# One chunk's down-sweep and first products moved from the opening into the first dense block, a 14-slot period there, and the experts' low parts subtracted from PSUM

**Profiler page.** How to read it: one execution, slowest core, us unless ns; L and a number is a source line. 1 busy time by engine, 2 the same in 40 slices (tenths; PEclk the granted TensorE clock), 3 DMA queues, 4 the chain that set the end, 5 groups by cost and what they waited for, 6 DMA issues and landing times. The chain is left out here.

```text
span 1680.6 us, 48665 instructions
## 1 busy us (share of the span) xinstructions
PE 1599.5 (95%) x20022; PEld 1528.4 (91%) x20022; DVE 1115.2 (66%) x2391; ACT 775.2 (46%) x1556; POOL 121.5 (7%) x215
## 2 busy tenths in 40 slices
PE   4778999999999999999999999999999999999998
PEld 3556899999999999999999999999999999999998
DVE  7887868768768668578668577577677686622221
ACT  5765555544444544534535444444444444432232
POOL 2111001001001001011001010010010010000000
PEclk8988999999999999999999999999999999999999
DMA  8897899777757866767757767677667667578866
GB/s 287 275 373 267 299 333 357 270 220 226 251 164 234 276 194 203 253 202 237 255 163 255 224 214 243 198 225 258 205 224 235 209 220 227 165 225 266 254 223 194
DMA packets 176250, 403.52 MB, mean 240 GB/s; under 512 B 31648, under 2 KB 65440, under 8 KB 176032
## 3 DMA queue, kind: packets, MB, share of 16 engines
q1 hardware_dynamic: 176032, 400.42, 73.6%
HBM read 357.88 MB, written 42.47 MB: 238 GB/s over the span
## 5 line engine op out<-in xcount | busy, mean ns | idle before, releaser
L1037 PE MATMUL ops<-wb,hid 128*128 128x384 f32 x3456 | 666.4, 339 | 6.2 <-DMA wb<-split 4.2
L1037 PEld LDWEIGHTS ops<-wb,hid 128*128 128x128 f32 x3456 | 597.9, 188 | 13.2 <-DMA wb<-split 5.8
L885 DVE TENSOR_TENSOR hid<-act_t,hid 128x384 fp32r<-128x384 f32 x384 | 213.4, 556 | 361.1 <-ACT act_t L577 241.6
L1025 PE MATMUL hps<-xt,wa 128*128 128x384 f32 x2304 | 440.5, 336 | 1.7 <-DMA wa<-split 1.7
L1025 PEld LDWEIGHTS hps<-xt,wa 128*128 128x128 f32 x2304 | 403.1, 188 | 3.0 <-DMA wa<-split 2.0
L577 ACT ACTIVATE hid<-hps 128x384 fp32r<-128x384 f32 x256 | 125.6, 491 | 503.8 <-PE hps L1025 503.7
L921 PEld LDWEIGHTS sc<-qx,K 64*64 64x64 f32 x9984 | 164.8, 140 | 71.2 <-issue 58.7
L1025 PE MATMUL hps<-x2t,wa 128*128 128x384 f32 x1152 | 217.7, 335 | 5.8 <-issue 4.2
L921 PE MATMUL sc<-qx,K 64*64 64x32 f32 (+1 forms) x9984 | 177.2, 224 | 41.6 <-issue 24.8
L1025 PEld LDWEIGHTS hps<-x2t,wa 128*128 128x128 f32 x1152 | 200.2, 188 | 8.7 <-issue 8.7
L579 ACT ACTIVATE hid<-hps 128x384 fp32r<-128x384 f32 x128 | 62.8, 491 | 201.8 <-PE hps L1025 200.9
(11 more groups left out here) (108 smaller groups left out, 1287.3 us busy)
## 6 DMA issues: line engine op xcount, KB each, us to landing
wa<-split SPq DMA_DIRECT2D x384, 384.0 KB, 4.0
wb<-split SPq DMA_DIRECT2D x384, 384.0 KB, 3.8
split<-w_split SPq DMA_DIRECT2D x33, 768.0 KB, 6.0
ins<-heads_in SPq DMA_DIRECT2D x48, 512.0 KB, 6.4
split<-hid SPq DMA_DIRECT2D x15, 768.0 KB, 6.6
w_raw<-w SPq DMA_DIRECT2D x34, 192.0 KB, 5.8
act_t<-w SPq DMA_DIRECT2D x30, 192.0 KB, 6.2
vd<-values SPq DMA_DIRECT2D x24, 192.0 KB
```

Of the source, the lines that this page charges most:

```text
L885: dve.tensor_tensor(h[:, 1], act_t[:, j % RG], h[:, 0].bitcast(F32), ALU.subtract).then_inc(h_lo, 1)
L1025: mm = pe.matmul(hps[:, j % 2, 0:TB], w[:, a, k], x[:, c, k], start=(k + a + c == 0), stop=(k == KT_ - 1 and a == 1))
L1037: mm = pe.matmul(ops[:, t, 0:DM], hid[:, j % RH, a, t * C:(t + 1) * C], wb[:, j % RB, c], start=first and a + c == 0, stop=last and a == 1)
```

**Old kernel.**

| | before |
|---|---|
| time, median of 3 runs | 1678.42 us (1677.82 to 1679.35) |
| profiled execution, own time | 1682.34 us |
| profiled execution, span | 1680.6 us |
| granted TensorE clock, mean | 0.987 |
| TensorE matmul busy | 1599.5 us (95%) |
| VectorE busy | 1115.2 us (66%) |
| ScalarE busy | 775.2 us (46%) |
| GpSimd busy | 121.5 us (7%) |
| DMA moved | 403.52 MB, 240 GB/s |

**Reference program.**

```python
def _attn_ref(q, k, v, a_re, a_im):
    mag = np.sqrt(a_re * a_re + a_im * a_im)
    scale = np.minimum(mag, 0.999) / (mag + 1e-06)
    a_re_n, a_im_n = (a_re * scale, a_im * scale)
    for t in range(S):                       # B, H, S, D = 4, 8, 768, 48
        ar, ai = (a_re_n[:, :, t, :, None], a_im_n[:, :, t, :, None])
        new_re = ar * S_re - ai * S_im
        new_im = ar * S_im + ai * S_re
        S_re, S_im = (new_re + np.einsum('bhd,bhe->bhde', k[:, :, t], v[:, :, t]), new_im)
        y[:, :, t] = np.einsum('bhd,bhde->bhe', q[:, :, t], S_re)
    return y

def _moe_ref(x, domain_probs, w1, w2):       # N, D, E, F = 3072, 384, 4, 1024
    p = domain_probs / (domain_probs.sum(-1, keepdims=True) + 1e-09)
    for e in range(E):
        out += p[:, e:e + 1] * (np.maximum(x @ w1[e], 0.0) @ w2[e])
    return out

def _moe2_ref(x, w_in, w_out):               # d_model, d_ff = 384, 2048
    h = x @ w_in
    return np.maximum(0.01 * h, h) @ w_out
```

**Modification.** Four things are edited.

1. The third chunk of the opening gets tables of its own (`DVE_LAST`, `ACT_LAST`). The up-sweep of the fourth chunk stays in them, behind the third chunk's own steps; the down-sweep, Q and K, m0, q0, k0, x1 and x2 are put into the first five or six slots of the first dense block (`DVE_HEAD`, `ACT_HEAD`).
2. The chunks of the first dense block begin at slots 5, 19 and 33, with tables for 14 slots (`PE_OPEN`, `ACT_OPEN`, `DVE_OPEN`).
3. For the experts' slots ScalarE writes only the high part of the ReLU; VectorE takes the low part as max(h, 0) minus the high part, straight from PSUM. TensorE, before it writes that PSUM buffer again, waits for VectorE's low part instead of ScalarE's second activation.
4. The first dense slot is computed ahead of the scores, no longer behind them.

```diff
+PE_OPEN = {1: ["s1", "s2"], 5: ["s3", "s4"], 8: ["s5", "s6"], 9: ["s7"], 10: ["t"], 11: ["z"], 13: ["x"]}
+ACT_OPEN = {1: ["x3", "k1"], 2: ["x4", "k2"], 4: ["n2"], 5: ["x5", "k3", "n3"], 6: ["x6", "k4"], 7: ["n4"],
+            8: ["x7", "k5"], 9: ["k6", "o"], 10: ["t"], 11: ["c"], 12: ["+x1"], 13: ["y", "s", "+k0", "+x2", "+n1"]}
+DVE_OPEN = {1: ["q1"], 2: ["k1", "q2", "k2", "m1", "m2"], 3: ["+n1"], 4: ["q3"], 5: ["+n2"],
+            6: ["k3", "q4", "k4", "m3"], 7: ["m4", "q5", "+n3"], 8: ["+n4", "+u0", "+u1", "+u2"],
+            9: ["k5", "q6", "k6", "m5", "m6"], 10: ["+u3", "+u4", "+u5", "+d6", "+d5", "+d4", "+d3", "+d2"],
+            11: ["+d1", "+d0"], 12: ["+w", "+m0"], 13: ["s", "+q0", "+k0", "y"]}
+OPEN_AT = (5, 19, 33)
+ACT_LAST = {0: ["k1"], 2: ["x3"], 3: ["n2"], 4: ["k2", "x4"], 5: ["k3", "x5", "n3"], 6: ["x6"], 7: ["k4", "n4"],
+            8: ["x7", "k5"], 10: ["k6", "o"], 11: ["t"], 12: ["c"], 14: ["y", "s"], 15: ["+n1"]}
+DVE_LAST = {0: ["q1"], 1: ["k1", "+n1"], 3: ["q2", "m1", "m2"], 4: ["k2", "q3", "+n2"], 5: ["k3", "q4"],
+            6: ["m3", "m4", "+n3"], 7: ["k4", "q5"], 8: ["k5", "q6"], 9: ["m5", "m6"],
+            10: ["k6", "+n4", "+u0", "+u1", "+u2", "+u3", "+u4", "+u5"], 13: ["s"], 14: ["y"]}
+DVE_HEAD = {0: ["d6", "d5", "d4", "d3", "d2"], 1: ["d1"], 2: ["d0"], 3: ["w"], 4: ["q0", "k0", "m0"]}
+ACT_HEAD = {4: ["x1"], 5: ["k0", "x2"]}
...
+def steps_at(att, moe, j, steady, first, last, opening, head):
+    if not att:
+        return []
+    if not moe:
+        table = last if j // SLC == CT - 1 else first
+        return [(att[0], j // SLC, what) for what in table.get(j % SLC, [])]
+    if isinstance(moe[0], int) and moe == (0, 0):
+        steps = [(att[0], CT, what) for what in head.get(j, [])]
+        for k, at in enumerate(OPEN_AT):
+            steps += [(att[0], CT + k, what) for what in opening.get(j - at, [])]
+        return steps
+    return [(att[0], att[1] * CT + j // SLC, what) for what in steady.get(j % SLC, [])]
...
                         gate(hid[:, j % RH, 0], j)
-                        act.wait_ge(h_lo, floor(G * SL + j - RG + 1))
-                        gate(act_t[:, j % RG], j)
+                        if j >= J1:
+                            act.wait_ge(h_lo, G * SL + j - RG + 1)
+                            gate(act_t[:, j % RG], j)
...
                 if j < J1:
-                    act.activation(to, h, ACT.Relu).then_inc(h_act, 1)
+                    act.activation(to, h, ACT.Relu).then_inc(h_act, 2)
...
                 dve.wait_ge(h_act, 2 * (G * SL + j + 1))
-                dve.tensor_tensor(h[:, 1], act_t[:, j % RG], h[:, 0].bitcast(F32), ALU.subtract).then_inc(h_lo, 1)
+                if j < J1:
+                    dve.scalar_tensor_tensor(h[:, 1], hps[:, j % 2, 0:TB], 0.0, h[:, 0].bitcast(F32), ALU.max, ALU.subtract)\
+                        .then_inc(h_lo, 1)
+                else:
+                    dve.tensor_tensor(h[:, 1], act_t[:, j % RG], h[:, 0].bitcast(F32), ALU.subtract).then_inc(h_lo, 1)
...
             def turn_y(n):
                 pe.wait_ge(y_cpd, n + 1)
-                if n + 1 < B * CB:
+                if n + 1 < B * CB and n + 1 != CT:
                     pe.wait_ge(masked, (n + 1) * 7 + 1)
...
             def mlp_in(G, j, xpar):
-                pe.wait_ge(h_act, floor(2 * (G * SL + j - 1)))
+                if 2 <= j < J1 + 2:
+                    pe.wait_ge(h_lo, G * SL + j - 1)
+                else:
+                    pe.wait_ge(h_act, floor(2 * (G * SL + j - 1)))
...
-                    elif moe and (j or has_before(G)):
+                    elif moe:
                         mlp_in(G, j, moe[1])
...
-                    elif moe and not j and not has_before(G):
-                        pe.wait_ge(y_evd, CT)
-                        mlp_in(G, j, moe[1])
```

More of the change, by code:

```diff
@@ L67 @@
 LATE_AT = range(LAG, LAG + 2 * (SL - len(EARLY_AT)), 2)
-HEADS_AT = 6
+SP_AT = {0: ["v"], 6: ["h"]}
 STORE_AFTER = 2
@@ L350, in phase @@
                             load_b(0, i)
[L351 to L357, removed]
+                    for b_, c_, what in steps_at(att, moe, j, SP_AT, SP_AT, SP_AT, SP_AT, {}):
+                        if what == "v":
+                            load_values(b_, c_)
+                        elif follower(b_, c_) and follower(*follower(b_, c_)):
+                            load_heads(*follower(*follower(b_, c_)))
                     piece = piece_at(moe, j - (STORE_AFTER if moe else REST_AFTER + 1))
@@ L442, in phase @@
                 for j in range(SL):
-                    for what in POOL_AT.get(j % SLC, []) if att else []:
-                        attend(att[0], att[1] * CT + j // SLC, what)
+                    for step in steps_at(att, moe, j, POOL_AT, POOL_AT, POOL_AT, POOL_AT, {}):
+                        attend(*step)
             for what in ("d", "t"):
@@ L552, in phase @@
                                                ACT.Copy).then_inc(x2_hi, 1)
-                            for what in ACT_AT.get(j % SLC, []) if att else []:
-                                attend(att[0], att[1] * CT + j // SLC, what)
+                            for step in steps_at(att, moe, j, ACT_AT, ACT_FIRST, ACT_LAST, ACT_OPEN, ACT_HEAD):
+                                attend(*step)
                         act.wait_ge(o_done, G * SL + j + 1)
@@ L557, in phase @@
                         gate(hid[:, j % RH, 0], j)
-                        act.wait_ge(h_lo, floor(G * SL + j - RG + 1))
-                        gate(act_t[:, j % RG], j)
-                    if att and not (moe and j == J1):
-                        for what in (ACT_AT if moe else ACT_FIRST).get(j % SLC, []):
-                            attend(att[0], att[1] * CT + j // SLC, what)
+                        if j >= J1:
+                            act.wait_ge(h_lo, G * SL + j - RG + 1)
+                            gate(act_t[:, j % RG], j)
+                    if not (moe and j == J1):
+                        for step in steps_at(att, moe, j, ACT_AT, ACT_FIRST, ACT_LAST, ACT_OPEN, ACT_HEAD):
+                            attend(*step)
                     if not moe and piece_at(moe, j - REST_AFTER) is not None:
@@ L738, in merge @@
                     dve.wait_ge(y_cpd, floor(n))
+                    if n == CT:
+                        dve.wait_ge(y_evd, n)
                 dve.wait_ge(sc_done, n * 8 + s + 1 + (s % 2 if s else 0))
@@ L855, in phase @@
                                               x[:, 0].bitcast(F32), ALU.subtract).then_inc(x2_rdy, 1)
-                    steps = (DVE_AT if moe else DVE_FIRST).get(j % SLC, []) if att else []
-                    for what in steps:
-                        attend(att[0], att[1] * CT + j // SLC, what)
+                    for step in steps_at(att, moe, j, DVE_AT, DVE_FIRST, DVE_LAST, DVE_OPEN, DVE_HEAD):
+                        attend(*step)
                     if moe and piece_at(moe, j - 1) is not None:
@@ L1095, in phase @@
                     G = moe[0] * 2 + moe[1]
-                    if has_before(G):
-                        pe.wait_ge(y_evd, (G + 1) * CT)
+                    pe.wait_ge(y_evd, (G + 1) * CT)
                     pe.wait_ge(w_lo, E_)
@@ L1104, in phase @@
                             mlp_out(G, j - LAG + i)
-                    elif moe and (j or has_before(G)):
+                    elif moe:
                         mlp_in(G, j, moe[1])
-                    steps = (PE_AT if moe else PE_FIRST).get(j % SLC, []) if att else []
+                    steps = steps_at(att, moe, j, PE_AT, PE_FIRST, PE_FIRST, PE_OPEN, {})
                     split_at = 1 if moe and j == J1 else len(steps)
-                    for what in steps[:split_at]:
-                        attend(att[0], att[1] * CT + j // SLC, what)
+                    for step in steps[:split_at]:
+                        attend(*step)
                     if moe and j == J1:
                         transpose_acc(G)
-                        for what in steps[split_at:]:
-                            attend(att[0], att[1] * CT + j // SLC, what)
-                        mlp_in(G, j, moe[1])
-                    elif moe and not j and not has_before(G):
-                        pe.wait_ge(y_evd, CT)
+                        for step in steps[split_at:]:
+                            attend(*step)
                         mlp_in(G, j, moe[1])
```

**Forecast.** The prediction took TensorE to bound the kernel from the first dense block on. It summed 1678.4 - 4 + 2 + 0.5 + 1 = 1677.9 us, less about 1 us for the clock: 1676.9 us, range 1671 to 1684.

**Outcome.** The kernel now needs 0.64% more time.

The changed kernel takes 1690.41 us (median of 4 runs, 1688.36 to 1694.52), the kernel before 1678.88 us beside it: a ratio of 1.0064, 95% interval 1.005 to 1.0078. The change makes the kernel 11.5 us slower, by the medians.

A forecast was written before the change was run, and what follows sets the result against it.

The forecast's parts named there:

- TensorE bounds the kernel from the first dense block on, and the change can bring time only in the opening: From first dense block to end: TensorE busy 185.43 of 189 us in a steady block, so gains lie only in the opening.
- The opening gets about 4 us shorter: End of the opening: three causes of TensorE's waiting and three ScalarE copies go, so the block begins about 4 us earlier.
- The scores move into the block, plus 2 us: First dense block: two levels of scores, 2.77 us of free work before, now come inside and cost about 2 us.
- the wait for weights comes sooner, plus 0.5: Block's begin: the first dense slots run bare, so the 1.7 us wait for weights comes sooner, plus 0.5 us.
- VectorE comes to 85 to 90% in the first block, which should cost TensorE about 1 us: First dense block: the moved sweep and 14-slot period bring VectorE to 85 to 90% busy, costing TensorE about 1 us.
- TensorE's clock may recover about 1 us: Block's begin: TensorE idles less before the block, so its clock may recover about 1 us.
- ScalarE's 256 dropped activations and VectorE's dearer low part are both off the path: Experts' slots: the dropped activations are off the path; VectorE's low part, from about 556 to 610 ns, is hidden.
- The strongest way to a slower kernel: Down-sweep slots with a combine: VectorE frees PSUM late, 0.5 us in 16 chunks, plus 8 us, 1685; chance of slower 0.21.

**Why the prediction was wrong.**

The forecast was 1676.9 us with 1671 to 1684 as its range; the kernel took 1690.41 us against 1678.88 before.

**The main cause.** The first dense block took 213.7 us for 192.7. In its new tables VectorE takes three up-sweep levels of the next chunk, 4.6 us of work, right ahead of the three products and two merges that a chunk's last level of scores waits for. TensorE stood 5.5, 3.4 and 3.0 us for them, 11.9 us where it had been 2.2, and lost 5.1 us more through its clock than in the kernel before, most of it in the stretches behind these waits. With only the order of these steps turned round the kernel took 1679.95 us, level with the kernel before (ratio 1.0000, 0.9987 to 1.0012), and the block 204.4 us. The 11.7 us by which that block is still longer than before are 8.6 us more of TensorE's waits, at several places, and 3.1 us more of its busy time, 2.0 of them the two levels of scores that moved in; a shorter opening and the cheaper low parts make up for them.

**TensorE bounds the kernel from the first dense block on, and the change can bring time only in the opening.** Half right. TensorE does bound it, and this is why each of its waits in the block costs time in full. But the steady blocks had something to give as well: see the low parts.

**The opening gets about 4 us shorter.** The direction was right, the size too small. The first dense matmul came at 154.1 us, where scores had begun at 161.4 and the dense slots at 164.1. In three traces with the old end of the opening the block was entered at 161.4, 159.1 and 160.5 us, in four with the new one at 153.5 to 155.5: about 6 us. The waits that the forecast named for TensorE's transpose of y, 1.77 us, did go. It had no term for the up-sweep, which moved too, from ahead of the last two merges to behind them: the third chunk's last scores came at 136.4 us where they had come at 140.0. No run separates these parts. The same order that helped in the opening, merges ahead of the up-sweep, was missing in the block's tables.

**The scores move into the block, plus 2 us; the wait for weights comes sooner, plus 0.5.** The size of the scores holds, the sign of the term doesn't. Two levels take 2.07 us at full clock inside the block, but they no longer stand ahead of the first dense matmul, where they took 2.7 us (161.38 to 164.08). The forecast took them there as free work while loads arrived, and this is where it counted them once too often: TensorE's waits at the block's begin were 2.3 us in three short waits, where one of 1.7 had been, so only 0.6 us of the 2.7 came back as waiting. Both terms together were worth about nothing, not 2.5 us.

**VectorE comes to 85 to 90% in the first block, which should cost TensorE about 1 us.** This is the step that failed. TensorE waited 14.0 us more in the block: 9.7 of them ahead of the last scores, 2.2 for ScalarE's activations after the switch to the last pair (2.4 against 0.2), the rest in short waits. The forecast priced a load, a share of busy time over a block, and a load says nothing of who waits. VectorE's work in the block did grow, from 145.0 to 159.3 us, but as the block grew too it was 75% busy before and after. With the same tables but 16 slots for each chunk VectorE was busy 71% of the block, and the waits for the merges were still 8.2 us and the time 1693.56 us. What counts is what stands in VectorE's queue between the scores of levels five and six, which TensorE now computes in slot 8 of a chunk, and the merges that level seven needs in slot 9. In the first chunk the queue from the merge of level four, begun at 195.0 us, to that of level six, ended at 208.8, is 13.8 us long; TensorE was through with its own work of that stretch after 8.4 us, at 203.4. The tables before also have the up-sweep ahead of these products, but spread over slots 7 to 9, with the scores of levels five and six in slot 9 and those of level seven in slot 10: most of it is done before the products can begin.

VectorE takes its queue strictly in order. The Trainium skill says so in "PSUM — Partial Sum Buffer", section "Engine vs sequencer instructions": the queues of ScalarE, VectorE and GpSimdE are strict FIFO. The traces agree twice over. Three up-sweep levels that nobody waits for yet (4.6 us) run first. And in the second chunk, in the kernel with the up-sweep moved, the combine of an expert's sum waits 3.6 us for TensorE, with work behind it whose scores were done 1.8 us before that wait ended.

**TensorE's clock may recover about 1 us.** At the block's begin it did in this trace: the granted clock was 1.00 from 150 to 200 us, where the kernel before had 0.83 from 160 to 170, which is 1.7 us. It isn't sure to: two further kernels with the same begin had 0.83 from 150 to 160. Behind the new waits the clock fell: 0.86, 0.80, 0.83, 0.85 and 0.83 in five stretches of 10 us, which are the level of 1.2 GHz mixed with that of 2.4 GHz. Nine matmuls that take 1.72 us took 2.93 us in one of them. Summed from 160 to 360 us, 8.5 us were lost against 3.4, about a fourth of the block's 21.0 us. That an idle TensorE falls to 1.2 GHz is also in the Trainium skill, "TensorE: Matmul & The Clock Gate", section "What's actually happening". The traces agree for the waits of 5.5, 3.4 and 3.0 us; behind others of like length the clock stayed at 1.00, as the last section shows.

**ScalarE's 256 dropped activations and VectorE's dearer low part are both off the path.** Right in that nothing was lost, wrong in that nothing was gained. With this part alone the kernel took 1676.96 us, 0.9977 of before (0.9966 to 0.9987), so about 4 us less by the ratio, and in every kernel with it the seven later blocks took 1318.1 to 1319.0 us, without it 1322.6 and 1323.9. TensorE's waits before scores between 352 and 1500 us were 11.0 and 11.9 us without it and about 7 with it. VectorE's new form reads PSUM and takes 554 ns where the old one took 556 and the forecast had 610: the price was borrowed from a row of another operation with another operand.

**The strongest way to a slower kernel: the experts' PSUM buffers come free too late, now that VectorE frees them.** It did not happen, so the kernel was slower in another way than the forecast's one. TensorE waited for these low parts only at the block's begin, 0.2 and 1.2 us; between 352 and 1500 us its waits name VectorE's low part once, with 0.3 us, and that in the last pair.

**What stays open.** In the second chunk of the kernel with the up-sweep moved a wait of 2.95 us is left, and the combine in slot 28 stands ahead of the merges there; tables in which it doesn't were not tried. The steps that ScalarE takes for a chunk ahead of its activation in slot 32 show in the trace (2.4 us of wait, then nine matmuls at low clock). With those steps put behind the activation the wait was 1.1 us and the block 2.6 us shorter; the time, 1677.90 us, isn't resolved from 1679.95.

**What to carry to other kernels.**

When a table of steps is compressed, don't price it by the busy share of the engine that gets more to do: take the step that the bounding engine waits for, and add up what stands ahead of it in the in-order queue since its inputs were ready, for each place where such a step falls, combines and switches of stage included. Work for the next round goes behind what this round's bounding engine needs, even if both fit. A wait of TensorE can cost more than its length, when a stretch at half clock follows: here 5.1 us beside 14.0 of waits.

**What the runs showed of the hardware.**

A subtraction with its input in PSUM, fused with max(h, 0), took 554 ns on VectorE for 128x384 where the plain one from SBUF took 556 in the kernel before and 558 in the changed one: at this size the two forms cost the same. The combine, of the same instruction and size and with its first input in PSUM too, but with a scale for each row, takes 611 ns; which of its differences makes the 57 ns no run shows.

```profile
L916 DVE SCALAR_TENSOR_TENSOR hid<-hps,hid 128x384 fp32r<-128x384 f32 x256 | 141.9, 554 | 234.2 <-ACT hid L606 234.2
L919 DVE TENSOR_TENSOR hid<-act_t,hid 128x384 fp32r<-128x384 f32 x128 | 71.4, 558 | 123.3 <-ACT act_t L608 122.8
L863 DVE SCALAR_TENSOR_TENSOR acc<-ops,p_nrm,acc 128x384 f32<-128x384 f32 x72 | 40.0, 611 | 50.8 <-PE ops L1074 50.8
```

Waits of like length did not all have a drop of the clock behind them: after 5.47, 3.41 and 2.99 us it came, after 1.44 us in the changed kernel and 2.95 us in the one with the up-sweep moved it did not (granted clock 1.00 from 270 to 280 us there), and in the kernel before it came after 1.31 us but not after 1.63 us.
